# First tile of a linear-attention and two-layer kernel: second lane one level behind, x split from PSUM by batch, new slot tables

### What is the reference?

```python
# q, k, v, alpha: (batch 4, heads 8, seq 768, head_dim 48), float32
for t in range(S):
    state = alpha[:, :, t, :, None] * state + einsum('bhd,bhe->bhde', k[:, :, t], v[:, :, t])
    y[:, :, t] = einsum('bhd,bhde->bhe', q[:, :, t], state)
x = y.transpose(0, 2, 1, 3).reshape(3072, 384)
h = x @ w_in1;  x = (h - tanh(h)) @ w_out1                                # d_ff 2048
h = x @ w_in2;  out = (maximum(h, 0) + alpha2 * minimum(h, 0)) @ w_out2   # d_ff 2048
```

### What does the change do?

In the first tile lane 1 works one level behind lane 0, and lane 0's first Y product stands ahead of lane 1's last score group. q's buffer is stored with the heads apart, so that lane 1's zeros are written second and not third. ScalarE writes a batch of x directly from PSUM as `x_hi`, and VectorE subtracts it from the same bank into `x_lo`. Lane 1 is placed by GpSimd, and half of its last copies are made by VectorE. The last score group of both lanes multiplies 64 rows for one head at a time. The four transposes of k run together behind the first layer slot, three small products follow the last Y product, a long warm-up of TensorE gives way to four tiny products, and `E_SLOTS`, `ST_SLOTS` and the order of the weights' splits are new.

```diff
-E_SLOTS = {1: (4, 7, 10, 12, 14, 18, 21, 24), 2: (4, 7, 10, 13, 16, 19, 21, 24), 3: (3, 6, 9, 11, 15, 18, 21, 24),
-           4: (3, 6, 9, 13, 15, 18, 21, 24), 5: (3, 6, 8, 12, 15, 18, 21, 24)}
-ST_SLOTS = (2, 2, 1, 1, 1)
+E_SLOTS = {1: (3, 6, 9, 13, 16, 19, 21, 24), 2: (3, 5, 8, 12, 15, 18, 21, 24), 3: (3, 6, 10, 13, 16, 19, 21, 24),
+           4: (3, 5, 9, 12, 15, 18, 21, 24), 5: (3, 7, 9, 11, 13, 16, 21, 24)}
+ST_SLOTS = (2, 1, 1, 1, 1)
...
-BEFORE = [[("level", lane, level) for lane in range(LANES)] for level in range(1, LEVELS + 1)]
-BEFORE += [[("Y", lane, 0)] for lane in range(LANES)]
+BEFORE = [[("level", 0, level)] + [("level", 1, level - 1)] * (level > 1) for level in range(1, LEVELS + 1)]
+BEFORE += [[("Y", 0, 0)], [("level", 1, LEVELS)], [("Y", 0, 1)], [("Y", 1, 0), ("Y", 1, 1), ("busy", 0, 0)]]
...
-WARM_UP = 4
+BUSY = 3
+FILLING = 4
-LEFT_OVER[0][0] = [("KT", 0), ("KT", 1), ("KT", 2)]
-LEFT_OVER[0][1] = [("KT", 3)]
+LEFT_OVER[0][0] = [("KT", b) for b in range(B)]
-W_BEFORE = {2: [0], 3: [1], 4: [2], 6: [3]}
-W_LO_BEFORE = {6: [0, 1], 7: [2, 3]}
+W_BEFORE = {2: [0], 3: [1], 4: [2], 5: [3]}
+W_LO_BESIDE = {0: [3]}
...
-            split(0, 0, 0)
...
-                    if e == 8:
-                        lo, to = 64 * (pr % 2), 256 * b + 128 * (pr // 2)
-                        mm = pe.matmul(at[lo:lo + 64, to:to + 128], k_t[:, x * C:x * C + C // 2],
-                                       moving(x, slice(0, C)), start=True, stop=True)
...
+                            mm = pe.matmul(banks_8(lane)[hh][lo:lo + 64, to:to + 64], k_t[rows, x * C:x * C + C // 2],
                                            q_w[rows, x, hh, C // 2:C], start=True, stop=True)
...
+            def busy():
+                for _ in range(BUSY):
+                    pe.matmul(acc[:, 1, 0:128], ident[:, :], ident[:, :], start=True, stop=True)
...
-            for _ in range(WARM_UP):
-                pe.matmul(ps[:, 1, 0:4 * D * 2], zeros[:, 0:128], zeros, start=True, stop=True)
             pe.wait_ge(const, 3)
+            for _ in range(FILLING):
+                pe.matmul(acc[0:32, 1, 0:32], ident[0:32, 0:32], ident[0:32, 0:32], start=True, stop=True)
+            pe.wait_ge(zeroed, 3)
...
                     if what == "Y":
-                        for i in range(DUO):
-                            b = DUO * lane + i
-                            act.wait_ge(y_done, b + 1)
-                            act.activation(x_in[:, :, b * C:(b + 1) * C],
-                                           lane_y[lane][i][:, 0:DM].rearrange("p (i t) -> p i t", i=KT),
-                                           ACT.Copy).then_inc(x_made, 1)
+                        b = DUO * lane + l
+                        act.wait_ge(y_done, b + 1)
+                        act.activation(x_hi[:, :, b * C:(b + 1) * C],
+                                       lane_y[lane][l][:, 0:DM].rearrange("p (i t) -> p i t", i=KT),
+                                       ACT.Copy).then_inc(x_hi_made, 1)
...
+            def x_low(b):
+                cols = slice(b * C, (b + 1) * C)
+                dve.wait_ge(x_hi_made, b + 1)
+                dve.tensor_tensor(x_lo[:, :, cols],
+                                  lane_y[b // DUO][b % DUO][:, 0:DM].rearrange("p (i t) -> p i t", i=KT),
+                                  x_hi[:, :, cols].bitcast(F32), ALU.subtract).then_inc(x_lo_made, 1)
...
+                    if what == "level" and l == LEVELS and lane == 1:
+                        dve.wait_ge(scored[lane], l + 1)
+                        for odd in range(2):
+                            to, frm = far_8(lane, 1, odd)
+                            dve.tensor_copy(to, frm).then_inc(copied[lane], 1)
+                    if what == "Y" and (lane, l) == (0, 1):
+                        weights([0])
+                        x_low(0)
+                        weights([1])
+                        x_low(1)
+                    if what == "Y" and lane == 1:
+                        if l == 0:
+                            weights([2])
+                        x_low(DUO + l)
...
-            for buffer in (q_early[:, 0:XL, :, :], state_d[:, :, :], q_early[:, XL:X, :, :]):
+            for buffer in (q_heads[:, :, 0:XL, :], q_heads[:, :, XL:X, :], state_d[:, :, :]):
...
+                    if lane == 1 and l == LEVELS - 1:
+                        pool.wait_ge(k_grown[lane], l)
+                        place_near_first(lane)
+                        pool.wait_ge(placed[lane], PLACED)
```

More of the change, by code:

```diff
@@ L125 @@
 SCORED, MASKED, PLACED, Q_GROWN, TREE = 8, 6, 4, 14, 7
-FAR_COPIES, LANE_FAR_COPIES = 8, 6
+FAR_COPIES = 8
 K_PARTS = 2
@@ L169, in attention_mlp @@
         with ExitStack() as before_passes:
-            q_early = before_passes.enter_context(nc.sbuf_tensor("q_early", [128, X, 2, C], F32))
+            q_heads = before_passes.enter_context(nc.sbuf_tensor("q_early", [128, 2, X, C], F32))
+            q_early = q_heads[:, :, :, :].rearrange("p s x t -> p x s t")
         x_hi = sb("x_hi", [128, KT, TT], F32R)
@@ L218, in attention_mlp @@
         lane_scores = [[ps[:, 0, :], ps[:, 1, :]], [acc[:, 0, :], acc[:, 1, :]]]
-        lane_y = [[py[:, :], ps[:, 0, :]], [ph[:, 0, :], acc[:, 0, :]]]
+        lane_y = [[py[:, :], ps[:, 0, :]], [ps[:, 1, :], acc[:, 0, :]]]
         lane_left = [[py[:, :], acc[:, 2, :]], [ph[:, 0, :], ph[:, 1, :]]]
         Y_BANK = [py[:, :], ps[:, 0, :], ps[:, 1, :], py[:, :]]
-        KT_BANK = [ps[:, 0, :], ps[:, 1, :], py[:, :], ps[:, 0, :]]
+        KT_BANK = [ps[:, 0, :], ps[:, 1, :], py[:, :], acc[:, 1, :]]
         BANK_8 = [ps[:, 1, :], ps[:, 0, :]]
+        LANE_BANK_8 = [[ps[:, 1, :], acc[:, 2, :]], [acc[:, 1, :], ph[:, 1, :]]]
         ST_BANK = [py[:, :], ps[:, 1, :]]
@@ L235, in scores_of, with banks_8 @@
                 return ps[:, (e - 1) % 2, :]
-            return lane_scores[lane][(e - 1) % 2][:, 0:512 if e == 8 else 256]
+            return lane_scores[lane][(e - 1) % 2][:, 0:256]
+        def banks_8(lane):
+            return BANK_8 if lane is None else LANE_BANK_8[lane]
         def left_totals(lane, l):
@@ L275, in attention_mlp, with of_odd, far_8 @@
         x_stored, stored = sem("x_stored"), sem("stored")
+        def of_odd(ap, odd):
+            return ap.rearrange("p (x odd h) t -> p x odd h t", odd=2, h=2)[:, :, odd, :, :]
+        def far_8(lane, hh, odd):
+            xs = xs_of(lane)
+            width = C // 2 * (xs.stop - xs.start) // 2
+            return (of_odd(prob[0:64, 2 * xs.start:2 * xs.stop, C // 2:C], odd)[:, :, hh, :],
+                    banks_8(lane)[hh][64 * odd:64 * odd + 64, 0:width].rearrange("p (x t) -> p x t", t=C // 2))
         def half_and_blocks(l):
@@ L332, in load_lane @@
                 sp.dma_start(k_t[:, cols], k[0:128, cols]).then_inc(ld_k[lane], 16)
-                sp.wait_ge(zeroed, 1 if lane == 0 else 3)
+                sp.wait_ge(zeroed, lane + 1)
                 for hh in range(2):
@@ L391, in load_x @@
                 sp.wait_ge(x_stored, 16 if is_tile(i, 0) else 16 * TILES)
-                sp.wait_ge(x_hi_made, TILES + i)
-                sp.wait_ge(x_lo_made, TILES + i)
+                sp.wait_ge(x_hi_made, B + TILES - 1 + i)
+                sp.wait_ge(x_lo_made, B + TILES - 1 + i)
                 sp.dma_start(x_in[:, :, :], tile_of(x1, i)).then_inc(ld_x, 16)
@@ L435, in group @@
             def group(lane, e, moving):
-                at = scores_of(lane, e)
+                at = scores_of(lane, e) if e < 8 else None
                 xs = xs_of(lane)
@@ L441, in group @@
                     b, pr = i0 // PAIRS, i0 % PAIRS
-                    if e == 8 and lane is None:
+                    if e == 8:
                         lo, to = 64 * (pr % 2), 128 * b + 64 * (pr // 2)
@@ L446, in group @@
                             rows = slice(64 * hh, 64 * hh + 64)
-                            mm = pe.matmul(BANK_8[hh][lo:lo + 64, to:to + 64], k_t[rows, x * C:x * C + C // 2],
+                            mm = pe.matmul(banks_8(lane)[hh][lo:lo + 64, to:to + 64], k_t[rows, x * C:x * C + C // 2],
                                            q_w[rows, x, hh, C // 2:C], start=True, stop=True)
-                        continue
-                    if e == 8:
-                        lo, to = 64 * (pr % 2), 256 * b + 128 * (pr // 2)
-                        mm = pe.matmul(at[lo:lo + 64, to:to + 128], k_t[:, x * C:x * C + C // 2],
-                                       moving(x, slice(0, C)), start=True, stop=True)
                         continue
@@ L496, in scores @@
                     else:
-                        pe.wait_ge(x_made, B * a)
+                        pe.wait_ge(x_made, B * n)
                     pe.wait_ge(ld_k[LANES], 16 * (n + 1))
@@ L527, in y_batch, with first_y @@
                 mm.then_inc(y_done, 1)
-            def first_y(lane):
+            def first_y(lane, i):
                 pe.wait_ge(prob_cleared[lane], 3)
@@ L533, in first_y @@
```

(75 more changed lines are left out.)

### What did one profiled run look like?

How to read it: one execution, slowest core, us unless ns; L and a number is a source line. 1 busy time by engine, 2 the same in 40 slices (tenths; PEclk the granted TensorE clock), 3 DMA queues, 4 the chain that set the end, 5 groups by cost and what they waited for, 6 DMA issues and landing times.

```text
span 946.4 us, 24139 instructions
## 1 busy us (share of the span) xinstructions
PE 916.5 (97%) x10648; PEld 754.0 (80%) x10648; DVE 571.6 (60%) x711; ACT 309.6 (33%) x511; POOL 195.7 (21%) x186
## 2 busy tenths in 40 slices
PE   4689999999999999999999999999999999999998
PEld 3568887888888888887888888888888888888886
DVE  7859866764865676586634455555565555655553
ACT  3634553253225324422544441221211211212212
POOL 6514323350333224032404430000000000000000
PEclk8599999999999999999999999999999999999999
DMA  5382145006203500530035020010010100100000
GB/s 143 112 247 73 36 74 175 3 2 172 77 3 55 193 3 2 105 144 2 2 121 214 1 68 1 1 66 0 25 41 0 66 0 0 66 0 0 33 1 34
DMA packets 32074, 55.90 MB, mean 59 GB/s; under 512 B 3056, under 2 KB 20464, under 8 KB 29936
## 3 DMA queue, kind: packets, MB, share of 16 engines
q1 hardware_dynamic: 31984, 54.55, 19.5%
HBM read 40.90 MB, written 9.44 MB: 53 GB/s over the span
## 4 chain that ended last, share of the span: by engine, by line
PE 95%; issue 1%; ACT 1%; DVE 1%; DMA 1%; SPq 0%; DVEq 0%
PE ph L628 42%; PE acc L637 14%; PE acc L639 14%; PE acc L638 14%; PE ps L464 4%; PE py L524 1%; PE ps L524 1%; DMA q_early<-q 1%; PE py L520 1%; PE ps L520 1%; PE acc L464 1%; PE ps L447 1%; PE ps L459 1%; DVE q_early L1023 0%; PE py L591 0%
## 5 line engine op out<-in xcount | busy, mean ns | idle before, releaser
L814 ACT ACTIVATE g_hi<-g 128x512 fp32r<-128x512 f32 x192 | 121.2, 631 | 433.4 <-PE acc L639 372.8
L1005 DVE TENSOR_TENSOR g_lo<-g,g_hi 128x512 fp32r<-128x512 f32 x192 | 145.6, 759 | 183.0 <-ACT g_hi L814 182.2
L637 PE MATMUL acc<-g_lo,w_hi 128*128 128x512 f32 x576 | 228.0, 396 | 0.0
L639 PE MATMUL acc<-g_hi,w_hi 128*128 128x512 f32 x576 | 224.9, 391 | 0.0
L638 PE MATMUL acc<-g_hi,w_lo 128*128 128x512 f32 x576 | 224.7, 390 | 0.0
L628 PE MATMUL ph<-x_hi,w_lo 128*128 128x512 f32 x576 | 166.8, 398 | 2.3 <-ACT x_hi L784 2.2
L628 PE MATMUL ph<-x_hi,w_hi 128*128 128x512 f32 x576 | 162.7, 391 | 0.0
L628 PE MATMUL ph<-x_lo,w_hi 128*128 128x512 f32 x576 | 162.4, 390 | 0.0
L637 PEld LDWEIGHTS acc<-g_lo,w_hi 128*128 128x128 f32 x576 | 108.2, 188 | 24.5 <-DVE g_lo L1005 1.8
L991 DVE TENSOR_TENSOR g<-ph,g 128x512 f32<-128x512 f32 x96 | 66.2, 690 | 101.1 <-ACT g L795 100.7
L628 PEld LDWEIGHTS ph<-x_hi,w_hi 128*128 128x128 f32 x576 | 108.7, 189 | 23.3
(11 more groups left out here) (117 smaller groups left out, 584.9 us busy)
## 6 DMA issues: line engine op xcount, KB each, us to landing
v_t<-v SPq DMA_DIRECT2D x6, 1024.0 KB, 6.4
a_t<-alpha SPq DMA_DIRECT2D x5, 1024.0 KB, 5.2
k_t<-k SPq DMA_DIRECT2D x5, 1024.0 KB, 7.0
x<-x_out SPq DMA_DIRECT2D x6, 768.0 KB, 8.0
x_in<-x SPq DMA_DIRECT2D x6, 768.0 KB, 5.1
kT<-trees SPq DMA_DIRECT2D x64, 64.0 KB, 2.1
q_w<-q SPq DMA_DIRECT2D x10, 384.0 KB, 6.6
out<-prob SPq DMA_DIRECT2D x5, 768.0 KB, 3.8
```

The source lines that it names most:

```text
L637: pe.matmul(acc[:, m, :], w_hi[:, f, part], g_lo[:, f % 2, :], start=(f == 0), stop=False)
L639: mm = pe.matmul(acc[:, m, :], w_hi[:, f, part], g_hi[:, f % 2, :], start=False, stop=(f == NF - 1))
L814: act.activation(g_hi[:, f % 2, :], g[:, f % 2, :], ACT.Copy).then_inc(g_hi_made, 1)
L1005: dve.tensor_tensor(g_lo[:, f % 2, :], g[:, f % 2, :], g_hi[:, f % 2, :].bitcast(F32), ALU.subtract).then_inc(g_lo_made, 1)
```

### How fast was the old version?

| | |
|---|---|
| median of 3 runs | 946.54 us (944.62 to 946.64) |
| profiled execution, own time | 947.93 us |
| its span | 946.4 us |
| TensorE busy | 916.5 us (97%) |
| VectorE busy | 571.6 us (60%) |
| ScalarE busy | 309.6 us (33%) |
| GpSimd busy | 195.7 us (21%) |

### What happened to the run time?

Change in run time: -0.32%.

| | kernel before | changed kernel |
|---|---|---|
| median of 17 runs | 946.64 us (943.46 to 951.1) | 943.51 us (941.82 to 946.58) |
| ratio | | 0.9968, 95% interval 0.9955 to 0.998 |
| profiled execution, own time | 947.93 us | 941.82 us |
| its span | 946.4 us | 940.3 us |

The change saves 3.1 us of the median (0.2 to 0.45%). The two profiled executions lie 6.1 us apart, twice as much: that of the changed kernel is the fastest of its 17 runs, and that of before is 1.3 us over its median. What the traces show in excess of 3 us therefore belongs to these two executions and not to the medians.

A forecast was written before the change was run, and what follows sets the result against it. TensorE was taken as nearly always busy (97%) from about 70 us, so the end moves by what the front saves. 3 to 4 plus 1.5, and up to 2 us from lighter copies, gave 6 us: 940.5 us, range 936 to 945.

The forecast's parts named there:

- Y products that end 3 to 4 us earlier: First tile: lane 0's level 2 fills about 3 us of VectorE's idle time, ending Y products 3 to 4 us earlier.
- lighter copies: ScalarE ahead of the Y products: half of lane 1's copies go to VectorE, lane 0's under its levels; up to 2 us.
- almost gapless behind the 3.83 us: VectorE in the front, kernel before: after standing 3.83 us for lane 1's q, its queue is almost gapless to 40.57 us.
- the copies of both lanes end just before the Y products: ScalarE, kernel before: both lanes' copies ended just before the Y products at 43.09 us.
- So 1.5 us goes: Behind the last Y product: of a 0.50 us copy and 1.49 us split, only one batch's 0.5 us copy is left.
- The four low parts and two half copies: Added on VectorE ahead of the first products; together about what the one 1.76 us split was.
- I count zero for the clock: First layer products may regain up to 1.8 us, Y at the lower clock may cost 2 to 3 us; counted zero.
- The transposes in one run are the same work.: The transposes, now done in one run, are claimed to be the same work; no saving or cost given.
- The new tables ... can bring little and may cost; I take zero.: Score groups move by a slot where TensorE hardly idles; taken as zero, with about 1 us either way.
- The forecast's own way to the other side: Groups two slots apart make TensorE wait 1 to 2 us in each of five tiles, near 949 us; slower: 0.07.

### Why the forecast gain was twice the measured one

**Main cause.** The change saved 3.1 us (ratio 0.9968, 0.9955 to 0.998) where 6 us were forecast. The term that failed is the largest of the sum, Y products that end 3 to 4 us earlier, with up to 2 us more from lighter copies: they ended at 47.6 us, and at 47.4 before. VectorE's filled idle time came back as slower operations (2.4 us more), and TensorE stood 2.92 us for ScalarE's row ahead of the first Y product. What the traces show as gained in the first tile, 2.3 us, lies behind them. The time, 943.5 us, lay in the forecast range, but by two errors of opposite sign. The new front (all of the change but the slot tables) brings far less than forecast, and is worth nothing without the new tables: with the new front and the old tables the kernel took 953.3 us (1.006, 1.0035 to 1.0086), with the old front and the new tables 949.4 us (943.2 to 960.5; ratio 1.0011, 0.9988 to 1.0033), with both 943.5 us. On the new front the tables are worth 9.8 us, 6.2 of them in the row of tile 1.

**"The Y products should end 3 to 4 us earlier", as lane 0's level 2 fills VectorE's 3.83 us of idle time.** This step failed. They ended at 47.6 us (47.4 before). The idle time was filled, but the same two operations of lane 1 that read q and alpha from SBUF took 2.61 us where they had taken 1.41, as GpSimd now works beside them, lane 0's second pair took 2.92 where it had taken 1.41, and VectorE's last level operation stood 1.08 us for ScalarE. Added up from VectorE's first operation to its last of the levels, its waits fell from 6.1 to 3.0 us, the slow pairs took 2.4 us more, and the first operation started at 8.42 and not at 7.63 us, as q landed later. The forecast also took VectorE as almost gapless behind the 3.83 us; in fact another 1.76 us stood there, behind a score group that had itself stopped for 2.47 us and resumed 2.4 us behind the start of a code fetch. The Trainium skill, "SBUF — State Buffer", section "Who interferes with whom", says that VectorE operations with two SBUF inputs contend with GpSimd operations that read SBUF, and that an exclusive lock decides. The trace agrees: operations of the same size with one input in PSUM kept their 1.40 us a pair beside GpSimd. Taking the stagger alone out of the changed kernel moved the first layer product by 1.6 us (49.89 against 48.28), so about half of the 3 to 4 us was there. The other parts of the new front cost about as much: without the stagger the Y products ended 1.8 us later than in the kernel before.

**"Up to 2 us from the lighter copies" on ScalarE.** This failed too. The copies became more and smaller (for lane 0 two, together 1.21 us, before; four, together 1.57 us, now), lane 0's placing of 2.58 us and a weight split of 0.84 us stand in the same row, and TensorE waited 2.92 us for the end of it. In a run with that one 0.84 us operation moved behind the Y products, the first Y product came 1.7 us earlier, half of it because the whole row started earlier in that trace. The forecast also had the copies of both lanes end just before the Y products; in the kernel before, lane 0's ended at 42.95 us and lane 1's ran on to 44.18 us.

**"So 1.5 us goes" behind the last Y product.** Right: 2.2 us became 0.7 us, the three small products included. The four low parts and two half copies that VectorE took over were sized at about 1.8 us together and took 3.1 us (2.2 and 0.87); TensorE stood 0.36 us for the last low part.

**"I count zero for the clock": up to 1.8 us back in the first slot, 2 to 3 us lost in the Y products.** Roughly right as a sum, but both parts were smaller. The first nine layer products took 2.8 and not 3.7 us. The first Y product took 1.94 against 1.11 us, as the granted clock rose at 44.4 and not at 42.8 us; that is 0.9 us back and 0.8 us lost.

**"The transposes in one run are the same work."** True for TensorE, but transposes and low parts also release loads. In the changed kernel q and alpha of tile 1 are issued 1.7 and 2.0 us later (47.4 and 49.5 us), behind VectorE's first low part, and k 4.4 us earlier (53.0 us), behind the transposes. So they meet in one stretch with full DMA engines (busy share 1.0 and more from 50 to 60 us): k landed at 61.3 us and its group started at 61.40. When the front was made 1.7 us faster still, k landed at 62.6 us, TensorE stood 3.45 us for it, and the time stayed (944.4 us against 943.5). When k's load was put first, TensorE stood 3.3 us for a weight slice, and the time was 947.7 us. So what a faster front saved in these runs was given back at the loads of the first 65 us. The forecast looked for no wait there.

**"The new tables ... can bring little and may cost; I take zero."** This step failed too, by 9.8 us on the new front. TensorE hardly idled beside the layers in the one trace read, and from this it was taken that the slots were indifferent. But VectorE was 90 to 96% busy beside tile 0's layers (70 to 100 us). With the new front and the old row, the fourth group of tile 1 comes two slots behind the third, and TensorE stood 2.7 us for a VectorE operation that ended 0.1 us before the group began. The new row puts four slots between them, and that wait is absent. It is only part of the 9.8 us: in the trace with the old tables VectorE accounts for 3.6 us of waits, and stalls inside groups, with no semaphore to wait for, account for 5.1 us. The forecast's own way to the other side, waits of 1 to 2 us in each of five tiles where groups stand two slots apart, did not come with the new tables: from 50.5 us on, the longest wait of TensorE in the changed kernel is 0.7 us. With the old row in tile 1 it did once: its fourth group, two slots behind the third, stood 2.7 us for VectorE.

**What the forecast did not have: waits for code.** TensorE stands inside groups of small products, and in two of the kernels inside a layer slot, and resumes 2.2 to 3.2 us after a 16 KB code fetch has started: 2.47 us in tile 1's first group and as much again in the first tile of the kernel before, 1.72, 1.21 and 2.22 us with the old tables on the new front. That code is what is missing is inferred from this. With 32 tiny products put ahead of the first score group these three vanished and stalls of 2.6 and 2.3 us stood elsewhere; as these products also delayed that group by 1.8 us (9.86 against 8.08), the run moved the timing as well as the code and does not part the two. "Runtime: NRT & Kernel Launch" of the Trainium skill, section "Instruction fetch mechanics", has code refilled in 16 KiB blocks of 256 instructions, and says that the cost of a block boundary is mostly hidden. The block size agrees with the trace's 16 KB; on the cost the measurement decides: in these stalls it is not hidden. A score group passes 128 weight loads and 128 products, 256 instructions, in 1.3 us.

**Not settled.** How much of the tables' remaining 3.6 us lies in VectorE's waits in later tiles, how much in where the code blocks fall, and how much in the clock behind both, wasn't tried apart; nor was it shown why the stalls inside groups fall where they do, or why VectorE comes late at tile 1's fourth group: with the same row it was in time in the kernel before, and also on the new front when 32 products more had delayed the first group by 1.8 us (and the time was still 955.0 us, 949.5 to 959.6). Of the new front only the stagger, the order of one group and one ScalarE operation were moved by themselves, so what q's new order, placing by GpSimd, the x split from PSUM and the missing warm-up are worth stays open. The 6.1 us between the two profiles splits roughly into 2.3 us at the end of the first slot, 1.5 us at tile 1's first group, 1.7 us for the clock behind it, and 0.7 us of later waits for code; that such stalls differ from run to run, and so why the medians lie only 3.1 us apart, is argued, not shown, since one run of each kernel has a trace. The four runs of the changed kernel with a mean clock of 0.998 took 944.8 to 946.6 us, the other thirteen 941.8 to 945.1 us.

### What carries over to other kernels?

Slots beside a bound engine are part of the front: when the first tile gets faster, ask which helper engine is nearly full beside it, and place the groups anew, or the gain turns into waits and a lower clock. Idle time of an engine is worth its length only if the work put there runs as fast there, so look at what its neighbours do in that stretch, and follow each saved microsecond to the next load that has to land. One trace of a kernel whose runs spread by 5 us cannot carry a 3 us conclusion; compare medians, and use the trace for places.

### What did the runs show of the hardware?

- TensorE stood in the middle of groups of small products, where no semaphore is waited for, 0.4 to 4.2 us at a time, and resumed 2.2 to 3.2 us after a 16 KB code fetch had begun; the profile calls it "issue". With 32 products more at the start, which also delayed the first score group by 1.8 us, those behind 40 us stood in other groups.
- "issue" can also be a semaphore: a 2.7 us "issue" ended 0.1 us after the VectorE operation that the group needs, and one of 3.45 us 0.1 us after k's load had landed.
- Two 64x512 VectorE operations with both inputs in SBUF took 1.41 us with GpSimd quiet and 2.5 to 2.9 us beside it; with one input in PSUM they took 1.40 us either way.
- The load of k for tile 1 (1 MB) took between 4.8 and 11.3 us from issue to landing in the ten kernels here. It took 5.1 us when issued 9.9 us after alpha's load, and 11.3 us when issued 2.5 us after it.
